# One attention and two matrix-product stages in one kernel: written-out units and a changed order of products, sums and first-unit steps

**Profiler page.** One profiled execution on the slowest core, in us unless ns is written; L12 is line 12 of the kernel. 1 busy time (PEld: TensorE's weight loads), 2 busy tenths in 40 slices (PEclk: granted clock), 3 DMA queues, 4 the chain that ended last, 5 costly groups with the idle time before them and its releaser, 6 DMA issues.

```text
span 2286.1 us, 35261 instructions
## 1 busy us (share of the span) xinstructions
PE 2223.2 (97%) x11664; PEld 1909.0 (84%) x11664; DVE 1538.9 (67%) x2922; ACT 1276.0 (56%) x2336; POOL 1155.8 (51%) x981
## 2 busy tenths in 40 slices
PE   8998999999999999999999999998998999999998
PEld 6876888888888888889998788887887888888998
DVE  6865866766776685686685576585576567668566
ACT  5644655665565565565565465464465556556555
POOL 3465654554465464465464364364354446446444
PEclk9999999999999999999999999999999999999999
DMA  9985476366467357457557447446536635635645
GB/s 332 350 276 229 158 231 216 129 207 218 138 204 235 125 171 229 163 174 229 202 183 217 170 170 217 150 154 191 184 129 184 191 123 172 224 124 171 225 144 154
DMA packets 286492, 439.66 MB, mean 192 GB/s; under 512 B 208096, under 2 KB 214496, under 8 KB 286304
## 3 DMA queue, kind: packets, MB, share of 16 engines
q1 hardware_dynamic: 279184, 409.82, 54.7%
q0 software_dynamic: 5264, 27.27, 3.1%
q10 hardware_dynamic: 1856, 0.23, 0.1%
HBM read 386.14 MB, written 51.12 MB: 191 GB/s over the span
## 4 chain that ended last, share of the span: by engine, by line
PE 49%; POOL 20%; issue 17%; DVE 7%; ACT 4%; DMA 2%; POOLq 0%; DVEq 0%; SPq 0%; ACTq 0%
PE up L1577 26%; POOL g L724 11%; PE x_acc L1577 10%; PE acc L1577 10%; POOL g_lo L714 4%; PE x_acc L1603 3%; ACT g L1006 2%; DMA qk_in<-in_k 1%; DVE t_sums L1384 1%; POOL vt_lo L732 1%; POOL vt_lo L738 1%; ACT func_out L974 1%; DVE func_out L1338 1%; DVE t_sums L1378 1%; DVE up L1360 1%
## 5 line engine op out<-in xcount | busy, mean ns | idle before, releaser
L724 POOL TENSOR_TENSOR g<-t_sums,g 128x512 fp32r<-128x512 f32 (+1 forms) x384 | 491.6, 1296 | 421.5 <-ACT g L1006 421.3
L714 POOL TENSOR_TENSOR g_lo<-func_out,g_hi 128x512 fp32r<-128x512 f32 (+1 forms) x264 | 327.3, 1270 | 590.5 <-ACT g_hi L942 590.4
L1577 PE MATMUL up<-vt_hi,ring 128*128 128x512 f32 (+1 forms) x1848 | 566.5, 388 | 0.0
L1577 PEld LDWEIGHTS up<-vt_hi,ring 128*128 128x128 f32 x1848 | 349.9, 189 | 60.1
L1577 PE MATMUL up<-vt_lo,ring 128*128 128x512 f32 (+1 forms) x924 | 364.1, 394 | 13.9 <-issue 12.1
L1312 DVE TENSOR_TENSOR held<-up,held 128x512 f32<-128x512 f32 (+1 forms) x132 | 89.7, 680 | 389.8 <-PE up L1577 386.1
L1006 ACT ACTIVATE g<-t_sums 128x512 fp32r<-128x512 f32 (+1 forms) x384 | 237.8, 619 | 182.2 <-DVE t_sums L1384 181.9
L1577 PE MATMUL x_acc<-g,ring 128*128 128x256 f32 (+1 forms) x2304 | 305.2, 282 | 12.1 <-ACT m_copy_a L951 12.1
L1577 PE MATMUL up<-x_lo,in_w_hi 128*128 128x512 f32 (+1 forms) x768 | 300.7, 392 | 2.9 <-DVE g L1380 1.9
L1577 PEld LDWEIGHTS x_acc<-g,ring 128*128 128x128 f32 x2304 | 287.9, 192 | 17.3 <-issue 12.3
L1577 PE MATMUL up<-x_hi,in_w_lo 128*128 128x512 f32 (+1 forms) x768 | 297.5, 387 | 0.0
(11 more groups left out here) (258 smaller groups left out, 3635.8 us busy)
## 6 DMA issues: line engine op xcount, KB each, us to landing
ring<-w_sums SPq DMA_DIRECT2D x192, 896.0 KB, 4.6
ring<-u_records SPq DMA_DIRECT2D x132, 896.0 KB, 6.0
d_ring<-d_records SPq DMA_DIRECT2D x70, 512.0 KB, 6.7
qk_in<-in_q SPq DMA_DIRECT2D x29, 384.0 KB, 4.2
qk_in<-in_k SPq DMA_DIRECT2D x29, 384.0 KB, 5.8
u_records<-g POOLq DMA_DIRECT2D x12, 896.0 KB, 10.5
v_in<-in_v SPq DMA_DIRECT2D x160, 64.0 KB, 2.4
out_rows<-out_sb SPq DMA_DIRECT2D x160, 64.0 KB, 2.1
```

The lines of the kernel that those rows point to most:

```text
L714: pool.tensor_tensor(g1_lo[:, i, 0:w], func_out[:, i, 0:w], g1_hi[:, i, 0:w].bitcast(F32), ALU.subtract).then_inc(g_lo_made, 1)
L724: pool.tensor_tensor(lo[:, cut, 0:half], t_sums[:, first - T1:first - T1 + 2, 0:half], hi[:, cut, 0:half].bitcast(F32), ALU.subtract).then ...
L1577: mm = pe.matmul(psum, a, b, start=start and n == 0, stop=stop and n == 2, skip_group_check=shared_bank)
```

**Starting point.**

| what | value |
|---|---|
| profiled execution, time / span | 2287.95 us / 2286.1 us |
| PE busy | 2223.2 us (97%) |
| PE weight load / DVE / ACT / POOL busy | 84% / 67% / 56% / 51% |
| granted PE clock, mean | 0.994 |
| PE busy in 1400 to 1500 us; 1500 to 1600; 1600 to 1700; 1700 to 1800 | 99.62; 91.82; 99.65; 92.60 us |
| PE waits: second-stage banks for ACT's copy (m_copy_a) | 12.1 us in 11 waits |
| PE waits: "issue" | 12.1 us in 2 waits |
| PE waits: token loads of q and k, at the start | 8.2 us in 5 waits |
| PE waits: d_ring for its load | 4.9 us in 2 waits |
| PE waits: first unit's low parts (DVE, L1299) | 4.7 us in 2 waits |
| PE waits: down product for GpSimd's low part (L714) | 3.1 us in 11 waits |
| PE matmul starts at the end of a unit: a product's first, the next product's first | 1391.12, 1391.96 us |
| three matmuls of a product without a gap between (1393.46 to 1394.14) | 0.68 us |
| low part of the next tokens' sums on POOL (L738) | 2414 ns each |

**Task.**

```python
def _attn_ref(q, k, v, tau):            # q, k, v: (2, 6016, 256)
    qn = q / (np.linalg.norm(q, axis=1, keepdims=True) + 1e-06)
    kn = k / (np.linalg.norm(k, axis=1, keepdims=True) + 1e-06)
    s = kn.transpose(0, 2, 1) @ qn / tau
    s = s - s.max(-1, keepdims=True)
    a = np.exp(s)
    a /= a.sum(-1, keepdims=True) + 1e-09
    return v @ a

def _moe_ref(x, w_gate, w_val, w_out):  # x: (12032, 256), d_ff 1536
    gate = 1.0 / (1.0 + np.exp(-(x @ w_gate)))
    return gate * (x @ w_val) @ w_out

def _moe2_ref(x, w_in, w_out):          # d_ff 2048
    h = x @ w_in
    return (h - np.tanh(h)) @ w_out

def reference(q, k, v, tau, **w):
    x = _attn_ref(q, k, v, tau).reshape(12032, 256)
    return _moe2_ref(_moe_ref(x, w_gate, w_val, w_out), w2_in, w2_out)
```

**Modification.** All four compute engines and the queue engine have the three looped units written out. In the gate products M3 comes ahead of M4, in the value products only for pair 0, and DVE's sums and products and ACT's sigmoids follow in that order. In the last pair DVE makes one of the four low parts that GpSimd made. The four sums of the next unit's tokens go to pairs 3, 4, 5, 6 (two each in 4 and 5 before) and their splits to pairs 12 and 13 (6 and 7 before). In the first unit the square root moves from step 8 to 2, the exponential stands between a step's sigmoids and its high parts, the low parts of the weight sums go one piece ahead on GpSimd, and one load of the down weights is issued earlier.

```diff
+    def order_of(p):
+        return FIRST_ORDER if p == 0 else [A_, C_, D_, B_]
-    SIGMA_ORDER = [A_, B_, C_, D_]
+    SIGMA_ORDER = [A_, B_, D_, C_]
+    FIRST_ORDER = [A_, D_, C_, B_]
...
-        ROOT_AT, INVERT_AT, EXP_AT, ATT_AT = 8, 9, 10, 11
+        ROOT_AT, NORM_AT, INVERT_AT, EXP_AT, ATT_AT = 2, 8, 9, 10, 11
-        BASE_AT, T_AT, T_SPLIT_AT = [1, 2], [4, 5], [6, 7]
+        BASE_AT, T_AT, T_SPLIT_AT = [1, 2], [3, 4, 5, 6], [12, 13]
...
+            load_d(0, 2, first=True)
             for n in range(FOLDS):
                 store_s_parts(n)
-                if n in (0, 1, 3, 5):
+                if n in (1, 3, 5):
                     load_d(0, 2 + (n + 1) // 2, first=True)
...
-            with sp.Fori(TILES_BATCH + 1, TILES - 2) as t:
+            for t in range(TILES_BATCH + 1, TILES - 2):
                 body(t, 1, W, W, 1, W, 1)
...
             def lo_of_pair(t, p, w):
-                n = pair_no(t, p)
-                for i in range(4):
-                    pool.wait_ge(g_hi_made, 4 * n + i + 1)
+                n, last = pair_no(t, p), p == U_PAIRS - 1
+                for place, i in enumerate(order_of(p)):
+                    if last and i == A_:
+                        continue
+                    pool.wait_ge(g_hi_made, 4 * n + place + 1)
                     pool.tensor_tensor(g1_lo[:, i, 0:w], func_out[:, i, 0:w],
                                        g1_hi[:, i, 0:w].bitcast(F32), ALU.subtract
-                                       ).then_inc(g_lo_made, 1)
+                                       ).then_inc(g_lo_made, 2 if last and place == 1 else 1)
...
             sum_piece(0)
+            lo_of_u_sums(0)
             lo_of_piece(0)
             sum_piece(1)
-            lo_of_u_sums(0)
             lo_of_u_sums(1)
+            lo_of_u_sums(2)
             lo_of_piece(1)
...
                 for s in range(2):
                     first_sigma(j, s)
+                if j == ROOT_AT:
+                    make_root(1)
                 if U_HI_AT <= j < U_HI_AT + FOLDS:
                     hi_of_u_sums(j - U_HI_AT)
+                if j == EXP_AT:
+                    make_exp(1)
                 for s in range(2):
                     first_hi(j, s)
...
             for j in range(2, J1):
-                if j == ROOT_AT:
-                    make_root(1)
-                if j == EXP_AT:
-                    make_exp(1)
                 first_chunk(j)
...
+                if d_first:
+                    dve.tensor_tensor(up[D_][:, cut], up[D_][:, cut], u2, ALU.add
+                                      ).then_inc(summed, 1)
                 dve.wait_ge(u_steps, PRODUCTS * n + M7)
-                dve.wait_ge(summed, done + 1)
                 dve.tensor_tensor(up[C_][:, cut], up[C_][:, cut], u2, ALU.add).then_inc(summed, 1)
...
+                    if p == U_PAIRS - 1 and place == 1:
+                        dve.wait_ge(g_hi_made, 4 * n + 1)
+                        dve.tensor_tensor(g1_lo[:, A_, cut], func_out[:, A_, cut],
+                                          g1_hi[:, A_, cut].bitcast(F32), ALU.subtract
+                                          ).then_inc(g_lo_ahead, 1)
...
                 loaded(t, i)
                 pe.wait_ge(sigma_made, 4 * n + 1)
                 u_product(val_steps, i, "M1", w)
-                pe.wait_ge(sigma_made, 4 * n + 4)
+                pe.wait_ge(sigma_made, 4 * n + 3)
                 u_product(val_steps, i, "M5", w)
                 u_product(val_steps, i, "M6", w)
+                pe.wait_ge(sigma_made, 4 * n + 4)
                 u_product(val_steps, i, "M7", w)
...
             def end_of_gate(n, i, w):
-                pe.wait_ge(gate_summed, 4 * n + 3)
+                pe.wait_ge(gate_summed, 4 * n + 2)
+                u_product(gate_steps, i, "M3", w)
+                pe.wait_ge(gate_summed, 4 * n + 4)
                 u_product(gate_steps, i, "M4", w)
-                pe.wait_ge(gate_summed, 4 * n + 4)
-                u_product(gate_steps, i, "M3", w)
...
-            with pe.Fori(TILES_BATCH + 1, TILES - 2) as t:
+            for t in range(TILES_BATCH + 1, TILES - 2):
                 body(t, W, W, W)
```

More of the change, by code:

```diff
@@ L94, in attn_two_mlp_kernel @@
                "M2": (A12, V21, A_), "M4": (A22, VT4, C_), "M3": (S4, V22, D_)}
-    M1, M5, M6, M7, M2, M4, M3 = range(1, PRODUCTS + 1)
+    M1, M5, M6, M7, M2 = range(1, 6)
+    GATE_ENDS, VAL_ENDS = {A_: M2, D_: 6, C_: 7}, {A_: M2, C_: 6, D_: 7}
     with ExitStack() as ctx:
@@ L299, in attn_two_mlp_kernel @@
         sigma_made, prod_made = sem("sigma_made"), sem("prod_made")
-        g_hi_made, g_lo_made = sem("g_hi_made"), sem("g_lo_made")
+        g_hi_made, g_lo_made, g_lo_ahead = sem("g_hi_made"), sem("g_lo_made"), sem("g_lo_ahead")
         down_made, x2_half_made = sem("down_made"), sem("x2_half_made")
@@ L559, in body @@
                     if fold and t == FOLDS and p == 4:
+                        load_d(t, p - 1)
                         sp.wait_ge(fold_stored[FOLDS - 1], 32)
-                    load_val(t, b, p)
-                    load_d(t, p - 1)
+                        load_val(t, b, p)
+                    else:
+                        load_val(t, b, p)
+                        load_d(t, p - 1)
                     if p < 5:
@@ L786, in _ @@
             sum_piece(0)
+            lo_of_u_sums(0)
             lo_of_piece(0)
             sum_piece(1)
-            lo_of_u_sums(0)
             lo_of_u_sums(1)
+            lo_of_u_sums(2)
             lo_of_piece(1)
             sum_piece(2)
-            lo_of_u_sums(2)
             lo_of_u_sums(3)
+            lo_of_u_sums(4)
             lo_of_piece(2)
             sum_piece(3)
-            lo_of_u_sums(4)
             lo_of_u_sums(5)
@@ L805, in _ @@
             body(TILES_BATCH, W, W_END, W, fold=True)
-            with pool.Fori(TILES_BATCH + 1, TILES - 2) as t:
+            for t in range(TILES_BATCH + 1, TILES - 2):
                 body(t, W, W, W)
@@ L908, in hold_d @@
                 if other_done is not None:
-                    act.wait_ge(other_summed, other_done + 3)
+                    act.wait_ge(other_summed, other_done + 4)
                 act.activation(held[:, HELD_D, 0:w], up[D_][:, 0:w], ACT.Copy).then_inc(copied, 1)
@@ L919, in hold_val, with sigmas @@
                 hold_d(val_steps, val_copied, n, w, gate_summed, 4 * n)
-            def sigmas(n, w, after_tanh=None):
+            def sigmas(n, p, w, after_tanh=None):
                 for i in SIGMA_ORDER:
                     if i == B_:
-                        act.wait_ge(gate_summed, 4 * n + 3)
+                        act.wait_ge(gate_summed, 4 * n + 4)
                     else:
-                        act.wait_ge(gate_steps, PRODUCTS * n + {A_: M2, C_: M4, D_: M3}[i])
+                        act.wait_ge(gate_steps, PRODUCTS * n + GATE_ENDS[i])
                     if after_tanh is None:
-                        act.wait_ge(g_lo_made, 4 * (n - 1) + i + 1)
+                        act.wait_ge(g_lo_made, 4 * (n - 1) + order_of(p - 1).index(i) + 1)
                     elif i == A_:
@@ L935, in hi_of @@
                 n = pair_no(t, p)
-                act.wait_ge(prod_made, 4 * n + i + 1)
+                act.wait_ge(prod_made, 4 * n + order_of(p).index(i) + 1)
                 if p == 0:
@@ L972, in tanh_of @@
                     act.wait_ge(g_lo_made, 4 * pair_no(t, U_PAIRS))
+                    act.wait_ge(g_lo_ahead, t)
                 block_no = (2 * k + e) % 4
@@ L1047, in both_subs @@
                     hold_gate(n, nxt, BOTH * t + BOTH - 2, first)
-                    sigmas(n, nxt, 2 * BOTH * (t + 1))
+                    sigmas(n, 0, nxt, 2 * BOTH * (t + 1))
             def whole_of_fold(n):
@@ L1076, in body @@
                 hold_a(gate_steps, gate_copied, n + 1, w, val_summed, 4 * n)
+                hi_of(t, 0, D_, w)
+                hold_d(gate_steps, gate_copied, n + 1, w, val_summed, 4 * n)
                 hi_of(t, 0, C_, w)
-                hold_d(gate_steps, gate_copied, n + 1, w, val_summed, 4 * n)
-                hi_of(t, 0, D_, w)
                 hi_of(t, 0, B_, w)
@@ L1084, in body @@
                     m = pair_no(t, p)
-                    sigmas(m, w)
+                    sigmas(m, p, w)
                     if fold and p == FOLD_AT:
@@ L1139, in _ @@
             body(TILES_BATCH, W, W_END, W, fold=True)
-            with act.Fori(TILES_BATCH + 1, TILES - 2) as t:
+            for t in range(TILES_BATCH + 1, TILES - 2):
                 body(t, W, W, W)
@@ L1301, in first_chunk, with add_up @@
                                       ).then_inc(first_lo_made, 1)
-            def add_up(u_steps, copied, summed, n, w, other_summed, other_done):
+            def add_up(u_steps, copied, summed, n, w, other_summed, other_done, d_first):
                 cut = slice(0, w)
@@ L1313, in add_up @@
                                   ).then_inc(summed, 1)
+                dve.wait_ge(copied, 2 * n + 2)
```

(67 more changed lines are left out.)

**Outcome.** Run time went down by 3.2%.

The kernel after took 2213.9 us (median of four runs, 2212.26 to 2216.27) where the kernel before took 2287.03 us beside it: a ratio of 0.968, with a 95% interval of 0.967 to 0.970. That is 73 us less, where 29 us were forecast. Measured again later it took 2216.7 us, 0.969 of the kernel before (0.968 to 0.970).

What follows compares the result with a forecast made beforehand. The prediction took TensorE, busy 97% of the span, as the bound, with only idle gaps to win: 2286.4 - 17.5 (loop) - 7 (first unit) - 4.5 (unit ends) = 2257.4 us. It predicted 2257 us, range 2247 to 2268.

Steps and rivals of the forecast that it cites:

- The 12.1 us for ACT's bank copies: TensorE's waits for ACT's bank copies: the change does not touch them, so all 12.1 us stay.
- Spreading the token sums: Token sums inside the pairs: spreading them gives little by itself, as PE has hardly any gaps there; no us given.
- The loop: Looped units' two repeats: PE idles 6.47 and 5.67 us; they cost 18.2 us, of which writing out returns 17.5.
- The ends of the units: Eleven unit ends: late product (0.84 us, not 0.68) and GpSimd waits (3.1 us in all) go; 0.4 a unit, 4.5 us.
- The first unit: First unit: three gaps and slow matmuls, about 14 us; earlier load, moved square root and sigmoids ahead win 7 us.
- The 3 us for slow matmuls: First unit, after the first and third gaps: late, slower matmuls worth some 3 us, from 0.77 and 0.78 against 0.50.
- first and third gap: First unit: of PE's three gaps of 2.92, 3.77 and 4.12 us, those followed by late matmuls at reduced pace.
- the earlier load: First unit: loading earlier should take away the first gap, 2.92 us.
- The rival of the forecast: Eleven unit ends: late splits in pairs 12 and 13 make PE wait 4 us each, 44 us, 2301 us; slower 0.02.

**Why the forecast had the direction and the parts, but not the size.**

The kernel became 73 us faster, 2287.0 to 2213.9 us, and 2257 us were forecast, in a range of 2247 to 2268. The main cause is what was forecast to be worth nothing: the four sums of the next unit's tokens, spread over four pairs of the second stage, and their splits, moved from pairs 6 and 7 to 12 and 13. Alone in the kernel before they gave 29.7 us (2258.5 against 2288.2 us); taken out of the kernel after they cost 26 to 29 us (2243.0 us, against 2216.7 and 2213.9 us in two measurements).

The step that failed. The forecast said: "The 12.1 us for ACT's bank copies are not touched and stay. Spreading the token sums gives little by itself; inside the pairs PE has hardly any gaps." It took the wait by its name, as one for ACT's copies alone, and the late starts inside the pairs as nothing. But ACT's copies stand in a fixed order behind other work, and that work waits for DVE. Two sums each made two of DVE's pairs 7.42 and 6.74 us long, where TensorE starts one every 5.25 us, so they took 3.7 us more than two of TensorE's. The two splits, 1.04 us each on ACT, then made the pairs of the chain DVE, ACT, GpSimd 4.8 and 5.2 us long instead of the 3.8 to 4.5 us seen without them, and hardly anything was caught up before the middle of the unit. TensorE paid 0.9 us before pair 8, for the sums, and 1.7 us around the copies, with the late starts behind both: 2.7 us in a unit, 30 us in eleven. With the sums and splits moved, DVE's four pairs with a sum took 5.69 and three times 4.95 us, and the waits for copies were gone. Moving the splits alone gave 8.0 us and spreading the sums alone 9.6: each left one of the waits standing or made a new one.

The loop. 17.5 us were forecast from the distance of equal places with and without a jump back, and writing out the loop alone gave 17.3. The 18 us at the two jumps are 12.1 us of gaps and 5.8 us of late and slow matmuls behind them, nearly all at a granted clock of 0.50. This step was right in its size, but silent on where the gaps sit: with the loop written out on TensorE alone only 5.0 us came, since ACT had an equal gap of 5.40 us and TensorE then stood 3.64 us for it.

The ends of the units. The mechanism was right and the term too small: 0.4 us a unit, 4.5 us in all, were forecast for the new order and DVE's low part, and the two alone gave 11.7 us, 6.9 of it the order's and 4.8 the low part's. The forecast read one gap of 0.16 us at a unit's end; the trace has three, of 0.16 to 0.26 us, each with 0.11 us of a slower next start, and 0.6 us before the last down products.

The first unit. 7 us of some 14 were forecast, and the edits alone gave 10.1. The 3 us for slow matmuls do not follow from the first matmuls that the forecast names (0.77 and 0.78 us against 0.50 are 0.55 us together). The starts behind the first and third gap do show 1.5 and 1.7 us, and 1.9 us more stand behind the second, which the forecast left out. Of the reasons one was wrong: the earlier load "should take away the first" gap, and it did, but alone it was worth nothing (2287.7 against 2286.9 us), because a low part of DVE was late at the same moment: TensorE stood 3.4 us for it there instead. The square root and exponential gave 5.3 us. GpSimd's low parts one piece ahead, which the forecast did not name, gave 7.7.

The sum. 17.3 + 29.7 + 11.7 + 10.1 is 68.8 us, of 73.1 measured. The 4.3 us between them lie within the intervals of the four, some 4 us each way. Among what is left may be a load of down weights put ahead of another load in one unit, where the kernel before waited 1.98 us (at 1268 us) and the kernel after does not; it was not run alone, and the rest stays open.

The rival of the forecast, late splits that back up behind the output sums (4 us a unit, 2301 us), did not come in the change. When the splits were moved and the sums were not, a wait of 1.2 us did come at a unit's end.

**What to carry to other kernels.**

When the bounding engine waits a little for an engine that is half idle, follow that engine's order back to the pair where its chain takes longer than the bounding engine's period, and look for bursts: work that fits on average (DVE 67%) can still miss its turn every unit. Measure the period of a repeated unit against the streaming time of its matmuls before calling its gaps small; here 178.9 us stood where the kernel after needs 174.4, though PE read 99.6% busy. And treat a wait in the profile as a place in a queue of waits: a load made earlier gave 0 us, and two moves that gave 8.0 and 9.6 us gave 29.7 together.

**What the runs showed of the hardware.**

A jump back in a hardware loop on all engines cost this kernel 8.7 us (17.3 for two), and at least two engines pay their own: TensorE stood 6.47 and 5.67 us, and ACT, once TensorE's loop was written out, 5.40 and 4.96 us, all with no releaser in the profile. For the others no run shows it. During the first gap, from 1575.2 us on, TensorE's granted clock fell to 0.50, the lower of its two levels, and it stayed there to 1582.0 us, 5.4 us into the work that followed; three matmuls of a product took 1.28 us from start to start instead of 0.68. The Trainium skill, page "Runtime: NRT & Kernel Launch", section "Instruction fetch mechanics", says that a taken branch to a target outside the window that is held makes the engine fetch it by DMA before it can go on; the traces agree with a stall of this kind. In the 7 us around the first gap (1570 to 1577 us) the DMA queues of the kind "instruction" moved five packets, and in the 6 us around the second (1758 to 1764 us) four, where the whole execution has 188, one in 12 us. Which engine these were for, and that it waited for them, no run here shows.

A wait of 0.2 to 0.4 us is hard to see in busy time. A matmul whose start came late has 0.50 us in the record instead of 0.39, and such starts, with the matmuls at the lower clock, make up some 25 of the 30.5 us that came out of what had been counted as busy.
